# Second gate of a two-MoE kernel computed on VectorE, and the h transposes placed inside the products

**Trace summary.** One profiled execution on the slowest core, in us unless ns is written; L12 is line 12 of the kernel. 1 busy time (PEld: TensorE's weight loads), 2 busy tenths in 40 slices (PEclk: granted clock), 3 DMA queues, 4 the chain that ended last, 5 costly groups with the idle time before them and its releaser, 6 DMA issues.

```text
span 1096.9 us, 21645 instructions
## 1 busy us (share of the span) xinstructions
PE 986.5 (90%) x6814; PEld 849.6 (77%) x6815; DVE 473.6 (43%) x1503; ACT 443.1 (40%) x993; POOL 499.9 (46%) x462
## 2 busy tenths in 40 slices
PE   5999999999489999999999996348999999997897
PEld 5898899889378888878888885237778787796896
DVE  3667666676621111132111112676546555551110
ACT  5776767766232222242222232013343333443431
POOL 7454444542143222225222226046696776866751
PEclk9999999999589999999999998559999999998999
DMA  6555556552461111115111110053433343325300
GB/s 143 149 143 148 149 134 158 144 132 70 150 210 48 39 39 39 33 34 189 41 38 39 39 39 29 5 183 110 178 107 105 129 151 141 107 106 181 136 29 29
DMA packets 55698, 111.66 MB, mean 102 GB/s; under 512 B 7472, under 2 KB 23984, under 8 KB 55664
## 3 DMA queue, kind: packets, MB, share of 16 engines
q1 hardware_dynamic: 46528, 84.10, 25.7%
q0 software_dynamic: 9136, 27.12, 7.1%
HBM read 91.42 MB, written 19.78 MB: 101 GB/s over the span
## 4 chain that ended last, share of the span: by engine, by line
PE 74%; DVE 6%; issue 5%; POOL 4%; DMA 4%; DVEq 3%; ACT 3%; POOLq 1%; ACTq 0%; SPq 0%
PE ps_bank L859 5%; PE ps_bank L994 4%; PE ps_bank L1010 4%; PE ps_bank L841 4%; PE ps_bank L843 4%; PE ps_bank L842 4%; PE ps_bank L860 4%; PE ps_bank L861 4%; PE ps_bank L1012 4%; PE ps_bank L1011 4%; PE ps_bank L731 3%; PE ps_bank L996 3%; PE ps_bank L995 3%; PE ps_bank L720 3%; PE ps_bank L748 3%
## 5 line engine op out<-in xcount | busy, mean ns | idle before, releaser
L1470 DVE TENSOR_TENSOR sb_hl<-ps_bank,sb_hh 128x512 fp32r<-128x512 f32 x52 | 35.6, 685 | 226.9 <-ACT sb_hh L1123 226.9
L1053 ACT ACTIVATE sb_probs<-sb_masked,sb_neg_max 128x260 f32<-128x260 f32 (+1 forms) x192 | 94.3, 492 | 66.0 <-DVE sb_neg_max L1253 62.6
L512 POOL TENSOR_TENSOR sb_kl<-sb_k_raw,sb_kh 128x768 fp32r<-128x768 f32 x32 | 58.6, 1831 | 119.9 <-ACT sb_kh L1066 119.7
L597 POOL TENSOR_TENSOR sb_w2l<-sb_w_raw,sb_w2h 128x1024 fp32r<-128x1024 f32 x44 | 106.1, 2428 | 5.2 <-DMA sb_x_in<-x_rows,sb_gather_at 2.6
L994 PE MATMUL ps_bank<-sb_xh,sb_w1h 128*128 128x384 f32 x256 | 94.3, 368 | 0.6 <-DVE sb_xl L1526 0.6
L649 POOL TENSOR_TENSOR sb_w1l<-sb_w_raw,sb_w1h 128x1024 fp32r<-128x1024 f32 x32 | 76.1, 2401 | 39.4 <-ACT sb_w1h L1104 39.2
L1253 DVE CUSTOM_DVE_ANT_0 sb_masked<-ps_bank,sb_mask 128x260 f32<-128x260 f32 (+1 forms) x192 | 75.7, 400 | 33.4 <-PE ps_bank L720 31.1
L859 PE MATMUL ps_bank<-sb_w2h,sb_hh 128*128 128x512 f32 x208 | 86.2, 414 | 3.7
L996 PE MATMUL ps_bank<-sb_xh,sb_w1l 128*128 128x384 f32 x256 | 86.6, 338 | 0.0
L995 PE MATMUL ps_bank<-sb_xl,sb_w1h 128*128 128x384 f32 x256 | 86.6, 338 | 0.0
L841 PE MATMUL ps_bank<-sb_w1h,sb_xh 128*128 128x512 f32 x208 | 82.9, 398 | 3.5 <-DVE sb_w1l L1459 1.8
(11 more groups left out here) (305 smaller groups left out, 2523.9 us busy)
## 6 DMA issues: line engine op xcount, KB each, us to landing
sb_w_raw<-w1b SPq DMA_DIRECT2D x8, 2048.0 KB, 8.7
sb_w_raw<-w2b SPq DMA_DIRECT2D x8, 2048.0 KB, 11.1
sb_q_raw<-qT SPq DMA_DIRECT2D x64, 192.0 KB, 3.5
sb_k_raw<-kT SPq DMA_DIRECT2D x64, 192.0 KB, 3.7
sb_v<-v_tiles SPq DMA_DIRECT2D x32, 192.0 KB
x_rows<-sb_x_pair SPq DMA_DIRECT2D x16, 384.0 KB, 3.6
sb_w_raw<-w1a SPq DMA_DIRECT2D x3, 2048.0 KB, 9.1
sb_w_raw<-w2a SPq DMA_DIRECT2D x3, 2048.0 KB, 9.9
```

**Old kernel.**

| what | value |
|---|---|
| median of 3 runs | 1097.84 us |
| span of the profiled execution | 1096.9 us |
| TensorE busy | 986.5 us (90%) |
| VectorE busy | 473.6 us (43%) |
| first MoE, 350 to 440 us: TensorE busy of 90 us | 89.14 us, granted clock 1.00 |
| same, VectorE, ScalarE and GpSimd busy | 15.90, 21.92 and 20.86 us |
| gate product of two tiles that follow each other starts at | 444.85 and 458.82 us |
| low parts of the next w1 (VectorE), at a change of expert | 489.65 to 494.28 us |

**Task.**

```python
x = softmax attention of 4 x 8 heads, 768 tokens each        # 3072 rows of 512
# first MoE: every row goes to its best expert
logits = x @ w_gate + modality_bias[modality_id]
e_idx = np.argmax(logits, axis=1)
...
for e in range(E):
    h = np.maximum(x[mask] @ w1[e], 0.0)                      # 512 -> 1024
    out[mask] = gate_w[mask, None] * (h @ w2[e])              # 1024 -> 512
# second MoE: 384 rows per expert, given out by logits2
logits2 = out @ w_gate2                                       # 512 -> 8, the "second gate"
...
```

**Change tried.** The second gate of a first-MoE tile no longer runs on TensorE. The gate matrix comes in transposed and is spread to all partitions by eight DMAs. For each tile VectorE multiplies the y rows by one gate row and sums, eight passes in all: five before the low part of the first half of h, three behind that of the second. Only the last tile keeps the old way. The transposes of the first half of h move into the middle of the second up half, those of the second half behind the second down chunk. The y rows are scattered one turn later, and the scaled y now waits for that scatter and for the sums. The h parts get buffers of their own.

```diff
+        product_rows = moved[:].rearrange("p v s t -> p (v s t)")[:, 0:E * DM].rearrange("p (e d) -> p e d", e=E)
...
+            for e in range(E):
+                sp.dma_start(gate_row[:, e], wg2T[e:e + 1].to_broadcast([P, DM])).then_inc(gate_row_loaded, 16)
             store_x(PAIRS - 2)
             store_x(PAIRS - 1)
...
                 with pool.Fori(first, end) as t:
                     note_places(t)
+                    scatter_y(t)
+                    note_next(t)
                     fetch_x(t + 2)
                     scatter_logits(t)
-                    scatter_y(t)
...
                 with pe.Fori(first, end) as t:
-                    up_product(t, e)
+                    up_product(t, e, 0, range(0, DC))
+                    up_product(t, e, 1, range(0, DC // 2))
                     transpose_h(t, 0)
-
-                    pe.wait_ge(y_copied, t + 1)
-                    transpose_rows(yt_ps, y_rows, yp_ready)
+                    up_product(t, e, 1, range(DC // 2, DC))
                     pe.wait_ge(gathered, t * 16 + 32)
                     transpose_rows(x_ps, x_rows, xp_ready)
+                    pe.wait_ge(y_copied, t + 1)
+                    down_product(t, e, range(0, FC // 4))
                     transpose_h(t, 1)
-                    down_product(t, e)
+                    down_product(t, e, range(FC // 4, FC))
...
             def scale_y(t):
                 act.wait_ge(y_ready, t + 1)
 
-                act.wait_ge(y_stored, t * 16 + 16)
-                act.wait_ge(yp_ready, t + 1)
+                act.wait_ge(y_stored, t * 16 + 32)
+                act.wait_ge(logits2_kept, t + 1)
...
+            EARLY = 5
...
+            def gate_sums(t, experts):
+                if 0 in experts:
+                    dve.wait_ge(y_copied, t + 1)
+                for x in experts:
+                    dve.tensor_tensor_reduce(product_rows[:, x], y_rows[:], gate_row[:, x], 1.0, 0.0, ALU.mult, ALU.add,
+                                             logits_sum[:, x:x + 1])
+
+            def keep_sums(t):
+                dve.drain()
+                dve.wait_ge(l_stored, t * 16 + 16)
+                dve.tensor_copy(logits_row[:], logits_sum[:]).then_inc(logits2_kept, 1)
...
                 with dve.Fori(first, end) as t:
+                    gate_sums(t, range(0, EARLY))
                     low_h1(t, 0)
-                    copy_y_t(t)
                     low_x1(t + 1)
                     low_h1(t, 1)
-
-                    keep_logits(t)
+                    gate_sums(t, range(EARLY, E))
+                    keep_sums(t)
```

More of the change, by code:

```diff
@@ L16, with attention_then_two_moes @@
 MASKED = -8.0e9
-def attention_then_two_moes(nc, qT, kT, v, mod_id, mod_bias, wg1, w1a, w2a, wg2, w1b, w2b, out):
+def attention_then_two_moes(nc, qT, kT, v, mod_id, mod_bias, wg1, w1a, w2a, wg2, wg2T, w1b, w2b, out):
     HEADS, D, S = qT.shape
@@ L135, in attention_then_two_moes @@
         logits_row = sb("logits_row", [P, E])
+        logits_sum = sb("logits_sum", [P, E])
         out_rows = sb("out_rows", [P, MT + 1])
@@ L212, in attention_then_two_moes, with sb_first @@
         xh, xl = sb("xh", [P, DC, NB], F32R), sb("xl", [P, DC, NB], F32R)
+        with ExitStack() as first_moe:
+            def sb_first(name, shape, dt=F32):
+                return first_moe.enter_context(nc.sbuf_tensor("sb_" + name, shape, dt))
+            hh1, hl1 = sb_first("hh1", [P, FC, P], F32R), sb_first("hl1", [P, FC, P], F32R)
+            gate_row = sb_first("gate_row", [P, E, DM])
         hh, hl = sb("hh", [P, FC, NB], F32R), sb("hl", [P, FC, NB], F32R)
@@ L239, in attention_then_two_moes @@
         params_loaded = sem("params_loaded")
+        gate_row_loaded = sem("gate_row_loaded")
         qk_loaded = [sem(f"qk_loaded{a}") for a in range(2)]
@@ L274, in attention_then_two_moes @@
         at_copied = sem("at_copied")
+        put_noted = sem("put_noted")
         gathered = sem("gathered")
@@ L572, in note_places, with note_next @@
                 settle(pool)
-                pool.tensor_copy(put_at[:], out_i[:, bass.ds(t, 2)])
+                pool.tensor_copy(put_at[:, 0:1], out_i[:, bass.ds(t, 1)]).then_inc(put_noted, 1)
+                pool.wait_ge(put_noted, t + 1)
+            def note_next(t):
                 pool.tensor_copy(gather_at[:], slot_token_i[:, bass.ds(t + 2, 1)]).then_inc(at_copied, 1)
@@ L585, in scatter_logits @@
             def scatter_logits(t):
-                pool.wait_ge(logits2_kept, t + 2)
+                pool.wait_ge(logits2_kept, t + 1)
                 settle(pool)
@@ L590, in scatter_y @@
             def scatter_y(t):
-                pool.wait_ge(y_copied, t + 2)
+                pool.wait_ge(y_copied, t + 1)
                 settle(pool)
-                put_rows(put_at[:, 1:2])
+                put_rows(put_at[:, 0:1])
             def low_w2(m, j, p):
@@ L625, in _ @@
             tiles, = order_of(pool, E - 1, END)
[L629 to L632, removed]
+            note_places(tiles)
+            scatter_y(tiles)
+            scatter_logits(tiles)
+            pool.wait_ge(y_stored, tiles * 16 + 32)
             settle(pool)
@@ L823, in gate_y @@
             def gate_y(t):
-                pe.wait_ge(y_t_ready, t + 1)
-                pe.wait_ge(logits2_kept, t + 1)
+                pe.wait_ge(y_t_ready, 1)
                 for c in range(DC):
@@ L829, in gate_y, with up_product @@
                 mm.then_inc(logits2_ready, 1)
[L831 to L844, removed]
+            def up_product(t, e, half, chunks):
+                if half == 0:
+                    pe.wait_ge(x_lo, t + 1)
+                cols = slice(half * F // 2, (half + 1) * F // 2)
+                hp = h_ps[half][:]
+                for c in chunks:
+                    if half == 0:
+                        pe.wait_ge(w1_lo[0], e * WP + c + 1 + WP)
+                    pe.matmul(hp, xh[:, c, 0:P], w1h[:, c, cols], start=(c == 0), stop=False)
+                    pe.matmul(hp, xh[:, c, 0:P], w1l[:, c, cols], start=False, stop=False)
+                    mm = pe.matmul(hp, xl[:, c, 0:P], w1h[:, c, cols], start=False, stop=(c == DC - 1))
+                    if c == DC - 1:
+                        mm.then_inc(h_ready, 1)
             def transpose_h(t, half):
@@ L851, in transpose_h, with down_product @@
                 mm.then_inc(ht_ready, 1)
-            def down_product(t, e):
-                for f in range(FC):
+            def down_product(t, e, chunks):
+                for f in chunks:
                     if f % (FC // 2) == 0:
@@ L858, in down_product @@
                         pe.wait_ge(w2_lo[0], e * WP + f // 2 + 1 + WP)
-                    pe.matmul(y_ps[:], hh[:, f, 0:P], w2h[:, f], start=(f == 0), stop=False)
-                    pe.matmul(y_ps[:], hh[:, f, 0:P], w2l[:, f], start=False, stop=False)
-                    mm = pe.matmul(y_ps[:], hl[:, f, 0:P], w2h[:, f], start=False, stop=(f == FC - 1))
+                    pe.matmul(y_ps[:], hh1[:, f], w2h[:, f], start=(f == 0), stop=False)
+                    pe.matmul(y_ps[:], hh1[:, f], w2l[:, f], start=False, stop=False)
+                    mm = pe.matmul(y_ps[:], hl1[:, f], w2h[:, f], start=False, stop=(f == FC - 1))
                     if f == FC - 1:
                         mm.then_inc(y_ready, 1)
-                    if f == FC // 2 - 1:
-                        gate_y(t)
             pe.wait_ge(gathered, 16)
@@ L1120, in hidden @@
                                    ).then_inc(h_kept, 1)
-                for half in range(2):
+                    if half == 1:
+                        high_x1(t + 1)
                     act.wait_ge(ht_ready, t * 2 + half + 1)
-                    act.copy(hh[:, half * FC // 2:(half + 1) * FC // 2, 0:P],
+                    act.copy(hh1[:, half * FC // 2:(half + 1) * FC // 2],
                              ht_ps[half][:].rearrange("p (f n) -> p f n", n=P)).then_inc(h_hi, 1)
-                    if half == 0:
-                        high_x1(t + 1)
             def scale_y(t):
                 act.wait_ge(y_ready, t + 1)
-                act.wait_ge(y_stored, t * 16 + 16)
-                act.wait_ge(yp_ready, t + 1)
+                act.wait_ge(y_stored, t * 16 + 32)
+                act.wait_ge(logits2_kept, t + 1)
                 act.activation(y_rows[:, 0:DM], y_ps[:], ACT.Copy, scale=slot_gate[:, bass.ds(t + 1, 1)]).then_inc(y_copied, 1)
@@ L1452, in keep_gates @@
                 dve.tensor_tensor(slot_gate[:, 1:], slot_gate[:, 1:], gates[:, 2], ALU.add).then_inc(gates_kept, 1)
-            credit(logits2_kept, 1)
+            EARLY = 5
             def low_w1(j, p):
@@ L1469, in low_h1 @@
                 fs = slice(half * FC // 2, (half + 1) * FC // 2)
-                dve.tensor_tensor(hl[:, fs, 0:P], ht_ps[half][:].rearrange("p (f n) -> p f n", n=P),
-                                  hh[:, fs, 0:P].bitcast(F32), ALU.subtract).then_inc(h_lo, 1)
```

(10 more changed lines are left out.)

**After the run.** New time over old: 0.9938, so faster.

The changed kernel took 1092.12 us (median of 4 runs, 1089.29 to 1094.20) against 1098.61 us for the kernel before; the ratio is 0.9938, with a 95% interval of 0.9914 to 0.9961. It is faster by 0.6%, and 21 us slower than predicted. One of the four runs of the kernel before took 2398.46 us; the other three have the median 1097.84 us, so the gain is 5.7 to 6.5 us.

What follows compares the result with a forecast made beforehand. TensorE was taken to set the first MoE's pace, with VectorE having to carry the passes: 1.3 us less per tile over 26 tiles gives 34 us, minus 5 and 2 is 27 us saved, 1071 us, range 1061 to 1097.

Steps and rivals of the forecast that it cites:

- The gain per tile: First MoE, TensorE: a tile falls from 13.97 to about 12.65 us, 1.3 us less; 26 tiles give 34 us.
- three groups of transposes at 0.44: First-MoE tile, TensorE: three groups of transposes are left, estimated at 0.44 us each.
- 0.3 for restarts: First-MoE tile, TensorE: 0.3 us for restarts behind the three groups of transposes that are left.
- 0.1 to 0.2 of wait: First-MoE tile: 0.1 to 0.2 us of wait for the low part of the second half of h.
- The price of a pass: VectorE: a multiply-and-sum pass of 512 takes at most 0.92 us, more likely 0.8, scaled from 424 ns for 260.
- The changes of expert: Two changes of expert: the next w1's low parts stand behind three late passes, costing 5 us in all.
- the stall: Each change of expert: low parts of w1 behind the three late passes stall for about 2.5 us.
- The way to slower that was named: Passes with both SBUF operands: about 1.3 us each, VectorE 15.5 us per tile, kernel 1138 us; over 2% slower given 0.18.
- The end: End of the first-MoE stage: the y scatter one turn later costs 1 to 2 us.

Runs made afterwards that it cites:

- the run with all four edits: The changed kernel with passes from PSUM, w2 low parts behind those of w1, gate rows loaded behind the x stores, y scatter ahead of w2 low parts: 1080.05 us.

**Why the prediction was wrong.**

**The main cause.** The kernel should have gained 27 us and gained about 6. VectorE now does the second gate in multiply-and-sum passes (gate passes), and a VectorE instruction with both inputs in SBUF took turns with GpSimd's four subtractions for the low parts of w2, which also read SBUF: a gate pass took 2.9 us in place of 0.69, a low part of w1 3.4 us in place of 1.2. In the first tile four passes lost 1.2, 2.2, 2.1 and 2.2 us, 7.7 in all, and the first y came 7.9 us later after the first up matmul. At a change of expert the low parts of w1 took 9.06 us, not 4.63, and two passes lost 2.2 us each, 8.9 us in all, and the step from y to y took 24.5 us, not 16.04. When the passes read y from PSUM, all 208 took 0.69 us under the same GpSimd work.

**The second cause, behind the first.** The diff also put the scatter of the y rows behind the same four subtractions, and ScalarE can't write the next y before it has landed. Issued just after a 2 MB weight load it took 7.5 to 8.1 us to land, so that even without the turns y came hardly sooner. With passes from PSUM, the low parts of w2 held back behind those of w1, and the load of the gate rows moved, the turns were gone and a change of expert still took 24.0 us where weights are loaded and 18.6 us where none are; the kernel took 1085.01 us. With the scatter moved ahead too, both changes took 16.8 us, the first MoE from its first up matmul to its last y 346.8 us in place of 363.6, and the kernel 1080.05 us. With the scatter moved alone, the changes took 26.0 and 25.9 us and the kernel 1094.39 us. So with the scatter out of the way the turns cost some 9.1 us per change, and with the turns gone the late scatter costs 7.2 us at one change and 1.8 us at the other. Holding back the low parts of w2 alone gave 1094.68 us: the four turns only fell on other instructions.

The Trainium skill has this rule, in "SBUF — State Buffer", section "Who interferes with whom": VectorE with two SBUF inputs contends with a GpSimd instruction that reads SBUF, through a port pair that they share. The section calls this pair an exclusive lock, so that one engine waits until the other's instruction ends. The traces agree: where both engines had a run of such instructions a pass waited about 2.2 us, against 2.4 us for one GpSimd subtraction alone, and passes from PSUM did not wait.

**The gain per tile was right.** It was put at 1.3 us, from 13.97 to about 12.65 us, by counting what TensorE no longer does and the wait that the moved transposes cover. It measured 12.6 us, and 23 such steps gave 31.1 us. A little of the agreement is luck: 48 product matmuls at 0.229 us, three groups of transposes at 0.44, 0.3 for restarts and 0.1 to 0.2 of wait add up to 12.7 to 12.8 us. A group took 0.35 us, and restarts and waits took slightly more than was put down for them.

**The price of a pass was right where nothing else ran, and taken as constant.** The sum took 0.8 to 0.92 us for a pass, scaled from a form with one input in PSUM. Alone the pass took 0.69 us. The step that failed was to use that price for the first tile and the changes of expert as well, without asking what GpSimd does there. The kernel before already had what was needed: GpSimd's low parts of w2 stood at 494.02 us, just when VectorE's from SBUF ended, and the diff moved the y scatter that kept them apart.

**The changes of expert were mis-sized.** The sum charged 5 us for both, for the low parts of w1 standing behind three late passes. Against the kernel before they took 16.9 us more, where the prediction's own terms (1.3 us less for the tile, 2.5 us more for the stall) come to 2.4 us more. The stall itself was sized about right: in the run with all four edits, where the late passes still stand ahead, a change takes 4.2 us more than a steady tile (16.8 against 12.6), and it took 2.1 us more in the kernel before (16.04 against 13.97), so the stall added 2.1 us a change where 2.5 were charged. What was missing is the turns and the late scatter.

**The first tile and the load were missing from the sum.** The first tile's 7.9 us come from the turns and, behind the wait of 7.17 us that they made for TensorE, a granted clock of 0.70 from 327 to 336 us. Removing the turns alone gave back only 2.2 us of them, as the scatter then held y. The 2 MB of gate rows, loaded ahead of the last stores of x, delayed a store that VectorE waits for by 2.35 us, TensorE stood still for 2.1 us, and the routing began 4.7 us late. With the load behind the stores it began as before, and the kernel took 1088.24 us, 3.9 us less.

**The way to slower that was named did not happen in its form.** It said that two SBUF inputs might halve the rate of every pass, to 1.3 us, and cost 40 us. The inputs were the right suspect and the mechanism was another: the rate is the same, and only what GpSimd reads at the same time makes a pass wait. Its price does not follow from its terms either: eight passes of 1.3 us and three low parts of 0.69 us are 12.5 us of VectorE per tile, not 15.5, and that still fits into a tile of 12.65 us.

**The end.** 1 to 2 us more were charged for the later scatter; the stretch from the last y to the second routing was 1.6 us shorter.

**What to carry to other kernels.**

Before moving work to VectorE, list where its inputs lie, and lay its instructions with two SBUF inputs beside GpSimd's in the timeline of every stage, not only of the steady one: each GpSimd instruction that reads SBUF can hold one of them for nearly its whole length (here 2.2 of 2.4 us), and putting one input in PSUM took the wait away. Then look for the wait that stands just behind the one you remove: here it was a scatter that landed 0.4 to 2 us before it was needed. When a store or scatter is moved by a turn, look for what it had kept apart, and for the buffer that waits for its landing at the places where weights are loaded. A load that nobody needs for 50 us can still cost time if it stands ahead of a store that someone waits for.

**What the runs showed of the hardware that was not expected.**

- Where VectorE and GpSimd both had a run of instructions that read only SBUF, they took turns one instruction each: slow passes start 2.8 us apart, 2.2 us of GpSimd and 0.6 us of their own, and GpSimd's subtractions grow too, from 2.4 us alone to a median of 2.83 us beside passes and 3.4 us beside low parts of w1. With the changed kernel's own order, and with the low parts of w2 held back, four GpSimd subtractions slowed four VectorE instructions each time.
- It is not always one for one: in the run with the scatter moved alone, a pass that began in the middle of the third subtraction of the first tile took 4.20 us, until the fourth had ended, and no subtraction was longer than 2.45 us. Why it did not get its turn between them is not shown.
- A multiply-and-sum pass of 128x512 took 0.69 us with both inputs in SBUF and 0.69 us with one in PSUM.
- A y scatter that was issued 0.8 us after a 2 MB weight load landed 8.1 us later, and 2.7 us later where no weights were being loaded; its issue took 1 us in both.
